# GpSimd splits the peeled expert's weights in pieces of 512 elements instead of 1024

**Trace summary.** How to read it: one execution, slowest core, us unless ns; L and a number is a source line. 1 busy time by engine, 2 the same in 40 slices (tenths; PEclk the granted TensorE clock), 3 DMA queues, 4 the chain that set the end, 5 groups by cost and what they waited for, 6 DMA issues and landing times.

```text
span 608.1 us, 9679 instructions
## 1 busy us (share of the span) xinstructions
PE 580.0 (95%) x3060; PEld 493.9 (81%) x3061; DVE 304.4 (50%) x719; ACT 245.0 (40%) x546; POOL 97.5 (16%) x142
## 2 busy tenths in 40 slices
PE   5898999889799999999999999999999999999995
PEld 4798899788678888888888888888888888888884
DVE  7566678867746326432364343544344544333431
ACT  4666666522254226222333333443333434333321
POOL 5530500981211111111000000002000002000002
PEclk9999999889999999999999999999999999999998
DMA  9795337411564511351143333235333235333201
GB/s 258 170 253 148 86 113 259 163 58 8 166 217 168 194 36 52 104 194 48 36 138 105 103 104 91 67 102 174 104 105 86 86 88 169 108 103 93 80 1 70
DMA packets 100175, 71.54 MB, mean 118 GB/s; under 512 B 36144, under 2 KB 85296, under 8 KB 100144
## 3 DMA queue, kind: packets, MB, share of 16 engines
q1 hardware_dynamic: 96880, 60.59, 33.8%
q0 software_dynamic: 3264, 10.56, 5.1%
HBM read 61.31 MB, written 9.82 MB: 117 GB/s over the span
## 4 chain that ended last, share of the span: by engine, by line
PE 85%; DVE 8%; ACT 3%; issue 1%; DMA 1%; POOL 0%; POOLq 0%; SPq 0%; DVEq 0%; ACTq 0%
PE bank L1291 11%; PE bank L1293 11%; PE bank L1292 11%; PE bank L1302 5%; PE bank L1304 5%; PE bank L1303 5%; PE bank L1001 4%; PE bank L1207 4%; PE bank L1209 3%; PE bank L1208 3%; PE bank L1186 3%; PE bank L1188 3%; PE bank L1187 3%; PE bank L1009 2%; PE bank L1195 1%; PE bank L1036 1%
## 5 line engine op out<-in xcount | busy, mean ns | idle before, releaser
L1729 DVE TENSOR_TENSOR hid<-bank,sig 128x512 f32<-128x512 f32 x36 | 24.9, 692 | 137.9 <-PE bank L1293 137.9
L762 ACT ACTIVATE probs<-probs,neg_max 128x184 f32<-128x184 f32 x96 | 42.2, 440 | 39.4 <-DVE neg_max L1414 39.0
L723 POOL DMA_INDIRECT out_dram<-o_sb,out_idx x12 | 11.7, 976 | 287.0 <-ACT o_sb L729 284.2
L1291 PE MATMUL bank<-x_hi,w_hi_g 128*128 128x512 f32 x144 | 56.6, 393 | 0.0
L1293 PE MATMUL bank<-x_hi,w_lo_g 128*128 128x512 f32 x144 | 56.1, 390 | 0.0
L1304 PE MATMUL bank<-w_hi_o,hid_lo 128*128 128x512 f32 x144 | 56.1, 390 | 0.0
L1291 PE MATMUL bank<-x_hi,w_hi_v 128*128 128x512 f32 x144 | 56.1, 390 | 0.0
L1292 PE MATMUL bank<-x_lo,w_hi_g 128*128 128x512 f32 x144 | 56.1, 390 | 0.0
L1292 PE MATMUL bank<-x_lo,w_hi_v 128*128 128x512 f32 x144 | 56.1, 390 | 0.0
L1302 PE MATMUL bank<-w_hi_o,hid_hi 128*128 128x512 f32 x144 | 56.1, 390 | 0.0
L1303 PE MATMUL bank<-w_lo_o,hid_hi 128*128 128x512 f32 x144 | 56.1, 390 | 0.0
(11 more groups left out here) (259 smaller groups left out, 1224.7 us busy)
## 6 DMA issues: line engine op xcount, KB each, us to landing
stage_g<-in_moe_w_gate_dram SPq DMA_DIRECT2D x36, 256.0 KB, 3.1
stage_v<-in_moe_w_val_dram SPq DMA_DIRECT2D x36, 256.0 KB, 3.6
stage_o<-in_moe_w_out_dram SPq DMA_DIRECT2D x36, 256.0 KB, 2.6
w_raw<-in_moe_w_dram SPq DMA_DIRECT2D x4, 1024.0 KB, 6.1
w_raw<-in_moe_w_dram SPq DMA_DIRECT2D x2, 2048.0 KB, 11.5
y_tokens<-y_cur POOLq DMA_DIRECT2D x13, 256.0 KB, 2.3
q_in<-in_q_dram SPq DMA_DIRECT2D x12, 256.0 KB, 3.1
k_raw<-in_k_dram SPq DMA_DIRECT2D x16, 192.0 KB, 3.6
```

Source lines behind the costliest of these rows:

```text
L1291: pe.matmul(bank[w][:, :], w_hi[u][w][:, cols], x2_hi[:, tg, kk, :], start=(kk == 0), stop=False)
```

**Old kernel.**

| what | value |
|---|---|
| median of 3 runs (lowest to highest) | 611.09 us (609.93 to 612.68) |
| profiled execution, its span | 609.7 us, 608.1 us |
| busy share of the span: TensorE, VectorE, ScalarE, GpSimd | 95%, 50%, 40%, 16% |
| mean granted clock of TensorE | 0.99 |
| the eight split pairs on GpSimd, first start to last end | 104.89 to 136.43 us |
| a rounding copy of 1024 columns, a subtract of 1024 columns | 1.04 us, 2.35 us |
| TensorE's waits for GpSimd, 84 to 165 us | none in the list of waits |
| TensorE's waits for VectorE, 84 to 165 us: x_tile, x_cur, h_lo, p_t | 4.8, 1.8, 1.6, 0.9 us |

**Computes.**

```python
def _moe_ref(x, w_gate, w_output_gate, w1, w2) -> np.ndarray:
    N, D = x.shape                      # 1536, 512; w1 8 x 512 x 1024, w2 8 x 1024 x 512
    ...
    logits = x @ w_gate
    e_idx = np.argmax(logits, axis=1)
    ...
    for e in range(E):
        mask = e_idx == e
        ...
        h = np.maximum(x[mask] @ w1[e], 0.0)
        ye = h @ w2[e]
        out[mask] = gate_w[mask, None] * eom[mask, e, None] * ye
    return out.astype(np.float32)

def reference(**kwargs):
    ...
    attn_out = _attn_ref(**attn_kwargs)
    B, H, S, D = attn_out.shape
    x = np.ascontiguousarray(attn_out.transpose(0, 2, 1, 3)).reshape(B * S, H * D)
    x = _moe_ref(x=x, **moe_kwargs)
    return _moe2_ref(x=x, **moe2_kwargs)
```

**Modification.** Each split of 1024 columns becomes two roundings of 512 columns and then two subtracts of 512 columns. For w1 the halves are columns 0 to 511 and 512 to 1023 of one chunk; for w2 they are the two rows of a pair. The roundings count up one new semaphore, which the subtracts wait for; the first subtract of each pair counts up a second new one (w1_half, w2_half), and TensorE waits for it as well in block 0. The semaphore w1_hi_ready (w2_hi_ready) is counted up by GpSimd itself after the subtracts are issued.

```diff
--- before.py
+++ after.py
@@ -301,6 +301,9 @@
         w2_loaded = sem("w2_loaded")
         w1_hi_ready = sem("w1_hi_ready")
         w1_split = sem("w1_split")
+        star_rounded = sem("star_rounded")
+        w1_half = sem("w1_half")
+        w2_half = sem("w2_half")
         w2_hi_ready = sem("w2_hi_ready")
         w2_split = sem("w2_split")
         waited = sem("waited")
@@ -669,19 +672,26 @@
             def split_star_w1(kk):
 
                 pool.wait_ge(w1_loaded[kk // 2], 16)
-                pool.tensor_copy(w1_hi[:, kk, :], w1_land[:, kk, :]).then_inc(w1_hi_ready, 1)
-                pool.wait_ge(w1_hi_ready, kk + 1)
-                pool.tensor_tensor(w1_lo[:, kk, :], w1_land[:, kk, :], w1_hi[:, kk, :].bitcast(F32), ALU.subtract)\
-                    .then_inc(w1_split, 1)
+                halves = (slice(0, 512), slice(512, F))
+                for half in halves:
+                    pool.tensor_copy(w1_hi[:, kk, half], w1_land[:, kk, half]).then_inc(star_rounded, 1)
+                for i, half in enumerate(halves):
+                    pool.wait_ge(star_rounded, 2 * kk + i + 1)
+                    ins = pool.tensor_tensor(w1_lo[:, kk, half], w1_land[:, kk, half], w1_hi[:, kk, half].bitcast(F32), ALU.subtract)
+                    ins.then_inc(w1_split if i else w1_half, 1)
+                pool.sem_inc(w1_hi_ready, 1)
 
             def split_star_w2(kk):
 
-                rows = slice(2 * kk, 2 * kk + 2)
+                rows = (2 * kk, 2 * kk + 1)
                 pool.wait_ge(w2_loaded, 16)
-                pool.tensor_copy(w2_hi[:, 0, rows, :], w2_land[:, rows, :]).then_inc(w2_hi_ready, 1)
-                pool.wait_ge(w2_hi_ready, kk + 1)
-                pool.tensor_tensor(w2_lo[:, 0, rows, :], w2_land[:, rows, :], w2_hi[:, 0, rows, :].bitcast(F32),
-                                   ALU.subtract).then_inc(w2_split, 1)
+                for row in rows:
+                    pool.tensor_copy(w2_hi[:, 0, row, :], w2_land[:, row, :]).then_inc(star_rounded, 1)
+                for i, row in enumerate(rows):
+                    pool.wait_ge(star_rounded, 2 * KD + 2 * kk + i + 1)
+                    ins = pool.tensor_tensor(w2_lo[:, 0, row, :], w2_land[:, row, :], w2_hi[:, 0, row, :].bitcast(F32), ALU.subtract)
+                    ins.then_inc(w2_split if i else w2_half, 1)
+                pool.sem_inc(w2_hi_ready, 1)
 
             for kk in range(KD):
                 split_star_w1(kk)
@@ -1175,11 +1185,14 @@
                 last.then_inc(xe_turned, 1)
 
 
-            def up(i, kth, chunks=range(KD)):
+            def up(i, kth, chunks=range(KD), halves=False):
                 pe.wait_ge(xe_lo_ready, i + 1)
                 for kk in chunks:
 
                     pe.wait_ge(w1_split, KD * kth + kk + 1)
+                    if halves:
+
+                        pe.wait_ge(w1_half, kk + 1)
                     for half in range(2):
                         hi = w1_hi[:, kk, half * 512:(half + 1) * 512]
                         lo = w1_lo[:, kk, half * 512:(half + 1) * 512]
@@ -1196,12 +1209,15 @@
                                         ident[:, :])
                 last.then_inc(h_turned, 1)
 
-            def down(i, kth, chunks=range(KF)):
+            def down(i, kth, chunks=range(KF), halves=False):
                 for kk in chunks:
                     if kk % 4 == 0:
                         pe.wait_ge(h_lo_ready[kk // 4], i + 1)
                     if kk % 2 == 0:
                         pe.wait_ge(w2_split, KF // 2 * kth + kk // 2 + 1)
+                        if halves:
+
+                            pe.wait_ge(w2_half, kk // 2 + 1)
                     hi = w2_hi[:, bass.ds(kth % 2, 1), kk, :]
                     lo = w2_lo[:, bass.ds(kth % 2, 1), kk, :]
                     pe.matmul(bank[5][:, :], h_hi[:, kk, :], hi, start=(kk == 0), stop=False)
@@ -1224,17 +1240,17 @@
                                      start=(t == 0), stop=(t == NT - 1))
                 last.then_inc(token_done, 1)
 
-            up(0, 0, (0,))
+            up(0, 0, (0,), halves=True)
             pe.wait_ge(logit_ready, NT - 1)
             turn_attended(NT - 1, 1)
-            up(0, 0, (1,))
+            up(0, 0, (1,), halves=True)
             gate_logits(NT - 1)
-            up(0, 0, (2, 3))
+            up(0, 0, (2, 3), halves=True)
             turn_x(1)
             rank()
             turn_h(0)
             up(1, 0)
-            down(0, 0)
+            down(0, 0, halves=True)
             tokens()
             turn_h(1)
             down(1, 0, range(0, KF // 2))
```

**Effect.** The kernel now needs 1.0% more time.

The changed kernel takes 616.12 us (median of 4; 615.05 to 618.51) against 610.51 us for the kernel before in the same session. The ratio is 1.0105, with a 95% interval from 1.0072 to 1.0137: slower by 5.6 us, where 2.3 us less had been forecast. (A ratio here is a figure over all runs of a comparison with its interval, and not the quotient of the two medians, which is 1.0092 here.) The profiled executions differ by 5.3 us in span (613.4 against 608.1 us).

The account below looks back on a forecast made before the run. Alternating TensorE and VectorE work of the last attention tiles, 104 to 137 us, was taken as the bound. Of 5.5 us waiting, halved pieces leave about 2.75; less 0.4, gain 2.3: 611.1 - 2.3 = 608.8 us, between 606.2 and 611.0.

Parts of the forecast that it names:

- The weights are not late for TensorE, and the last split ends near 138 us.: Between 84 and 165 us TensorE waits for no GpSimd result; sixteen more GpSimd instructions leave the split 8 us early.
- Small VectorE instructions are held until the running GpSimd instruction ends.: Last attention tiles, 104 to 137 us: VectorE instructions on 6 or 8 columns take over a microsecond, against 0.18 us unheld.
- An arrival waits half a piece, so halved pieces halve the holds and give 2.75 us.: GpSimd's weight splits: of 5.5 us waiting in held VectorE instructions, halved pieces leave about 2.75 us.
- five holds in the sum: Held VectorE instructions on the chain: 1.76, 1.28, 0.95, 1.45 and 0.98 us, together 6.42; about 0.90 without the hold.
- Phases shift and cost 0.4 us.: 0.4 us taken off the gain, because phases shift and neighbouring VectorE instructions can be held again in the next piece.
- Later GpSimd work is taken up by slack.: Sixteen more GpSimd instructions delay the two token gathers by about 1 us, which their landing slack takes up.
- What is gained or lost before 161 us stays.: From 161 us TensorE is continuously busy, so what is gained before it stays.
- The way to the slower side: With twice the pieces, VectorE instructions that slipped through are each caught once and the second gather arrives late: 612.6 us.

**Why the prediction was wrong.**

The prediction had the right place and the right conflict, and a wrong rule for how it resolves. The main cause of the slowdown: while GpSimd splits w2, its pieces stand queued behind a token gather and follow each other without a pause, and a small VectorE instruction that arrives then is passed over at every boundary between pieces until GpSimd pauses. The order round, round, subtract, subtract removed the pause of 0.08 us that each pair had between its rounding and its subtract. The row_eps of the last two attention tiles (the instruction that adds a constant to the row sums, for which the division waits), on the chain of waits, grew from 1.45 and 0.98 us to 4.16 and 3.67 us. With a single wait value changed, so that the pause comes back between the roundings and the subtracts of w2 and all else of the change stays, the kernel took 608.91 us, ratio 0.9982 to the kernel before, against 1.0105 for the change.

Point by point:

- *The weights are not late for TensorE, and the last split ends near 138 us.* Right: after, too, TensorE waits for no GpSimd result between 84 and 170 us; its waits for VectorE's divided tiles (x_tile) grew from 4.8 to 10.2 us. The last split ended at 137.79 us.
- *Small VectorE instructions are held until the running GpSimd instruction ends.* Right for every hold of the profile before, and the basis of the sum. The Trainium skill, page "SBUF — State Buffer", section "Who interferes with whom", has one port pair shared by VectorE and GpSimd and locked for a whole instruction, the other engine blocked. The holds agree (a rounding ends at 133.98, row_eps at 134.02). That the loser gets in when that instruction finishes, as the section "Summary: rules for kernel authors" of the same page of the Trainium skill has it, holds in the profile before, but not after the change: there row_eps was held over four more pieces (4.23 us), and the measurement decides.
- *An arrival waits half a piece, so halved pieces halve the holds and give 2.75 us.* This step failed. It assumes that VectorE gets in at each boundary. The profile before could not bear that for a stretch without pauses, since each of its pairs had one. A hint lay in its own rows: the row_eps of 0.18 us at 116.29 us was read as one that met an idle GpSimd, but it fell into the pause of 0.08 us between a rounding (to 116.24) and its subtract (from 116.32). Of the five holds in the sum, the two in w2 were to fall from 2.43 us and rose to 7.83. With w2 alone halved the kernel took 617.35 us (ratio 1.0111), with w1 alone halved 610.01 us (ratio 0.9997). With w2 kept in pieces of 1024, and only its order changed so that the pause goes, it took 616.18 us (ratio 1.0081): order, not size.
- *Phases shift and cost 0.4 us.* Of the right kind where VectorE gets in: in the w1 stretch the three held instructions fell from 3.99 to 1.45 us on the chain, two row_eps were newly held for 0.51 and 0.53 us, and the kernel gained 1.08 us between two tiles. But with w1 alone halved that gain can't be measured in the whole time (ratio 0.9997).
- *Later GpSimd work is taken up by slack.* Right in the change itself (the second gather went from 128.52 to 129.62 us). It would not have been right without the holds: with pauses after every rounding (round, subtract, round, subtract) row_eps took 0.96 and 0.63 us, and yet the kernel took 610.77 us (ratio 1.0018), as 3.81 us of the gather at 130.60 us stood on the chain.
- *What is gained or lost before 161 us stays.* Right: 5.49 us behind at the token copy of block 2, 5.3 us at the end.
- *The way to the slower side* was named as small VectorE instructions each caught once more, and a late gather, with 612.6 us. It was too small by the same failed step: it counts one more piece, where row_eps was held over four.

From 104.7 to 145 us TensorE's clock took the same share in the two profiled executions, but at different places. The mean granted clock (1.00 is 2.4 GHz; the two levels are 2.4 and 1.2):

| window, us | before | change | pause put back in w2 |
|---|---|---|---|
| 104.7 to 119.5 | 0.95 | 1.00 | 1.00 |
| 119.5 to 129 | 0.86 | 1.00 | 1.00 |
| 129 to 139 | 0.87 | 0.83 | 1.00 |
| 139 to 145 | 1.00 | 0.72 | 1.00 |

The share of the clock that is missing comes to 0.05 x 14.8 + 0.14 x 9.5 + 0.13 x 10 = 3.4 us before and 0.17 x 10 + 0.28 x 6 = 3.4 us after. Before, a slow stretch lies between the divisions of tiles 9 and 10 (of the 12 attention tiles, counted from 0): from x_tile of tile 9 to row_eps of tile 10 the chain takes 8.77 us (116.74 to 125.51) against 7.13 us after (116.77 to 123.90). That hides 1.6 us of the longer holds there. After, a slow stretch lies behind the last x_tile, where TensorE had waited for the held row_eps, and the part from it to the logits takes 1.6 us longer (134.28 to 137.97 us before, 138.10 to 143.37 us after). So the 5.40 us more in the two row_eps come out in full by the token copy that ends the stage. Over the timed runs the granted clock was 0.983 to 0.992 for the change, and 0.985 to 0.996 for the kernel before in the later sessions; a part of the difference of the medians may be the clock's, and no run separates it. The same holds for the run with the pause put back (0.988 to 0.998): the holds, 7.83 us in the change and at most 0.81 + 0.38 us there, differ by 6.6 us, and the two ratios by 1.2%, or 7.5 us.

**What to carry to other kernels.**

When a second engine can hold up the engine on the critical path, look at the pauses between its instructions as well as at their length: a wait on the instruction just ahead costs 0.08 us and can be what lets the other engine in. Before estimating a hold as half a piece, find in the trace an instruction that was let in between two pieces in the same situation (queued behind the same thing, no pause ahead). And shortening the holds moves the chain to the next thing. With the pause put back in w2 alone the kernel gained only 0.2% on the one before. GpSimd's pieces then held other VectorE instructions on the chain (0.22 us each before):

```profile
136.08 1.36 DVE slot_part L1469
...
137.70 0.97 DVE onehot_z L1471
```

With a pause after every rounding, the gather that GpSimd issues behind the splits came next.

**What the runs showed that was not expected.**

- VectorE can be passed over many times. With no pause ahead of it, row_eps missed four boundaries in the change (4.23 us), and with w2 in pieces of 1024 without pauses it missed the boundary between two subtracts (2.92 and 3.31 us).
- A pause lets in an instruction that waits for it, and also one that comes later. With a pause in each second pair of w2, row_eps ended within 0.03 us of the start of the pause. With one in every pair, and the last at 123.4 us, row_eps was let in at the overlapping boundary of 125.95 us.
- What precedes the pieces decides. With GpSimd waiting for each gather to land ahead of w2, and the pieces unchanged, row_eps got in after 0.39 us, with pieces that overlap by 0.05 us, and four later VectorE instructions within 1.24 us; the kernel took 610.05 us (ratio 1.0002). By what mechanism this comes about no run shows. That the w1 pieces escape for the same reason (GpSimd idled ahead of them too) agrees with all eight runs made, but was not tried by itself.
- Splitting costs GpSimd little: two roundings of 512 take 1.16 us and two subtracts 2.49 us, against 1.04 and 2.35 us for 1024.
